# An attention, dense and expert kernel on one core: the first run's second tile begun before the ranks, running counts, logits in column groups

**Profile.** The page is one execution under the profiler, slowest core; times in us unless marked ns, Lnnn a source line. Parts: engine busy times, 40 slices in busy tenths (PEclk is TensorE's granted clock), DMA queues, the critical chain, the costliest instruction groups (busy, mean ns, idle before and its releaser), DMA issues. The chain is left out here.

```text
span 1097.0 us, 19584 instructions
## 1 busy us (share of the span) xinstructions
PE 1058.8 (97%) x6802; PEld 836.9 (76%) x6802; DVE 678.8 (62%) x1528; ACT 626.1 (57%) x1315; POOL 90.6 (8%) x134
## 2 busy tenths in 40 slices
PE   6889999999999899999999999999999999999994
PEld 2356666666666699999999999999987888888883
DVE  7967777677779697666756656758753352632320
ACT  6967777676768576656555556657631442622320
POOL 0000000000000000000100100101022331332211
PEclk9989999999999999999999999999998999999997
DMA  7762252343422440000000000201115351621110
GB/s 215 273 222 55 56 173 51 89 134 88 118 69 79 134 158 1 29 30 30 10 21 29 29 1 29 78 29 39 54 39 189 123 198 38 212 92 40 42 38 25
DMA packets 103348, 92.18 MB, mean 84 GB/s; under 512 B 63434, under 2 KB 75082, under 8 KB 103242
## 3 DMA queue, kind: packets, MB, share of 16 engines
q1 hardware_dynamic: 98010, 79.33, 23.1%
q0 software_dynamic: 4192, 11.07, 3.2%
q10 hardware_dynamic: 1056, 0.61, 0.2%
HBM read 66.19 MB, written 25.73 MB: 84 GB/s over the span
## 5 line engine op out<-in xcount | busy, mean ns | idle before, releaser
L1013 PE MATMUL score<-dl_xt,dl_weights 128*128 128x384 f32 x1152 | 220.6, 339 | 0.0
L1013 PEld LDWEIGHTS score<-dl_xt,dl_weights 128*128 128x128 f32 x1152 | 201.9, 188 | 5.0
L591 ACT ACTIVATE at_prob<-at_neg,at_negmax 128x576 f32<-128x576 f32 (+1 forms) x160 | 124.6, 779 | 52.6 <-DVE at_negmax L672 43.5
L1177 ACT ACTIVATE dl_val<-score 128x384 f32<-128x384 f32 x96 | 47.1, 491 | 145.6 <-PE score L1013 144.9
L1267 DVE SCALAR_TENSOR_TENSOR dl_sq<-dl_sq,dl_val 128x384 f32<-128x384 f32 x96 | 53.5, 557 | 111.4 <-ACT dl_sq L1179 111.2
L672 DVE CUSTOM_DVE_ANT_0 at_neg<-score,at_bias 128x576 f32<-128x576 f32 (+1 forms) x160 | 113.9, 748 | 6.4 <-PE score L421 6.0
L1792 PE MATMUL o_acc<-dl_weights,ex_ht_hi 128*128 128x512 f32 (+1 forms) x336 | 109.9, 408 | 4.2 <-issue 4.2
L1761 PE MATMUL score<-dl_weights,ex_xt_hi 128*128 128x512 f32 x336 | 107.3, 401 | 1.4 <-DVE ex_xt_lo L1883 1.4
L436 PE MATMUL o_acc<-at_prob_t,at_v_nat 128*64 128x512 f32 (+1 forms) x320 | 85.7, 616 | 0.6 <-DVE at_o_sb L700 0.6
L1476 POOL DMA_INDIRECT slot_dram<-slot_rows,slot_i x18 | 18.1, 1006 | 765.6 <-DVE slot_i L1348 761.1
L429 PEld LDWEIGHTS pt_b<-id_sb,at_prob 128*128 128x128 f32 (+1 forms) x320 | 32.4, 141 | 62.5 <-issue 48.7
(11 more groups left out here) (218 smaller groups left out, 2167.6 us busy)
## 6 DMA issues: line engine op xcount, KB each, us to landing
dl_raw<-in_moe_w SPq DMA_DIRECT2D x12, 1024.0 KB, 6.1
ex_raw_b<-in_moe_w SPq DMA_DIRECT2D x8, 1024.0 KB, 5.6
at_bias<-bias_dram SPq DMA_DIRECT2D x3, 2304.0 KB, 8.7
bias_dram<-at_prob SPq DMA_DIRECT2D x20, 288.0 KB, 3.0
at_v_nat<-in_v SPq DMA_DIRECT2D x16, 288.0 KB, 3.1
bias_dram<-at_rows_sb SPq DMA_DIRECT2D x16, 288.0 KB, 4.5
dl_x_nat<-x_dram SPq DMA_DIRECT2D x18, 256.0 KB, 3.3
x_dram<-dl_x_sb SPq DMA_DIRECT2D x6, 768.0 KB, 3.5
```

The source lines that it names most:

```text
L591: nc.scalar.activation(prob[n % 2][0:m, c, :], neg[c][n % 2][0:m, :], ACT.Exp, bias=negmax[c][n % 2][0:m, 0:1], scale=-1.0, accum_out=tota ...
L1013: last = nc.tensor.matmul(h_ps[m % NHB][:, 0:CN], w[f // KT][:, k, fc], x[c % 2][:, k, :], start=k == 0 and n == 0, stop=k == KT - 1 and n ...
L1177: nc.scalar.activation(val[m % 2][:, :], h, ACT.Square).then_inc(act_step, 1)
```

**Starting point.**

| what | value |
| --- | --- |
| time, median of 3 runs | 1099.4 us (1099.4 to 1099.6) |
| profiled execution, its own time | 1098.7 us |
| its span | 1097.0 us |
| TensorE busy (page, part 1) | 1058.8 us, 97% |
| VectorE / ScalarE busy | 678.8 us, 62% / 626.1 us, 57% |
| TensorE busy, 400 to 800 us | 400.0 of 400.0 us |
| TensorE idle, all of 400 us to the end, before work | 4.2 us (issue, L1792), 1.4 us (L1761), 0.3 us (L1091) |
| granted clock 816 to 818, 818 to 820, 820 to 828 us | 1.00, 0.61, 0.50 |
| VectorE's plan, L1397 to L1422 | 823.50 to 828.80 us |
| one expert tile in the steady state | 12.4 us, of which up-projection 5.5 and down-projection 5.7 |
| mean of one record of L1761 / L1792 | 401 / 408 ns |

**Task.**

```python
h = x @ w_in                       # 512 -> 2048
x = (h - np.tanh(h)) @ w_out       # 2048 -> 512
logits = x @ w_gate                # 8 experts
expert_idx = np.argmax(logits, axis=1)
probs = softmax(logits)            # gate_w: the chosen one's
for e in range(8):
    xe = x[expert_idx == e]
    out[expert_idx == e] = gate_w * (np.maximum(xe @ w1[e], 0) @ w2[e])   # 512 -> 1024 -> 512
```

**Modification.** It does these things. Each of a tile's four logits products goes to 32 partitions of its own in PSUM, with the gate's columns as the stationary operand and 128 tokens as columns; ScalarE copies the parts out, and one product for each tile with a constant 128 x 8 matrix (`pick`) adds them up. The counts of tokens seen are kept for each tile on VectorE, so that the ranks need two products instead of seven, and the counts one instead of four. In the last handover the second tile's rows are turned and its up-projection is done ahead of the last ranks. The third gather is issued ahead of the last chunk's scatter. Each down-projection is done in two halves, with a hidden turn of the next tile behind each, and the last one is written out in every branch with fixed weight slices.

```diff
...
+        N_CONSTS = 7
         X_PREP = {0: 0, 3: 1, 6: 2}
         X2_TURN = [{8: 0, 10: 1, 12: 2} if c < CHUNKS - 1 else {4: 0, 6: 1, 8: 2} for c in range(CHUNKS)]
-        CHOOSE = [FT + 1] * (CHUNKS - 2) + [12]
-        RANK = [FT + 3] * (CHUNKS - 2) + [13]
+        PARTS_READ = [FT - 1] * (CHUNKS - 2) + [11]
+        SUM = [FT] * (CHUNKS - 2) + [12]
...
+        def tokens_by(c):
+            return seen[:, c * CH % (2 * CH), :]
...
                 last.then_inc(x2_turned, 1)
             def logits(c, j):
+                pe.wait_ge(pick_set, 2)
                 for k in range(KT):
-                    last = nc.tensor.matmul(route[:, j * NE:(j + 1) * NE], x2_t[j][:, k, :], gate_sb[:, k, :],
-                                            start=k == 0, stop=k == KT - 1)
+                    gate = gate_sb[:, k:k + GROUP // NE, :].rearrange("p k e -> p (k e)")
+                    last = nc.tensor.matmul(route[k * GROUP:(k + 1) * GROUP, PARTS + j * P:PARTS + (j + 1) * P], gate,
+                                            x2_t[j][:, k, :], start=True, stop=True)
                 if j == CH - 1:
-                    last.then_inc(logits_done, 1)
+                    last.then_inc(parts_done, 1)
+            def sum_logits(c):
+                pe.wait_ge(parts_read, c + 1)
+                pe.wait_ge(pick_set, 2)
+                for j in range(CH):
+                    last = nc.tensor.matmul(route[:, j * NE:(j + 1) * NE], parts_sb[:, j * P:(j + 1) * P], pick[:, :],
+                                            start=True, stop=True)
+                last.then_inc(logits_done, 1)
             def ranks(c):
                 pe.wait_ge(chosen_done, c + 1)
-                pe.wait_ge(seen_set, c + 1)
+                pe.wait_ge(seen_set, c + 2)
                 out = route[:, RANKS:2 * RANKS]
                 nc.tensor.matmul(out, before_sb[:, :], chosen[:, :, :].rearrange("p j e -> p (j e)"), start=True, stop=False)
-                for j in range(CH):
-                    nc.tensor.matmul(out[:, j * NE:(j + 1) * NE], ones[:, :], seen[:, :], start=False, stop=False)
-                for j in range(1, CH):
-                    for i in range(j):
-                        last = nc.tensor.matmul(out[:, j * NE:(j + 1) * NE], ones[:, :], chosen[:, i, :],
-                                                start=False, stop=j == CH - 1 and i == j - 1)
-                last.then_inc(ranks_done, 1)
+                ahead = seen[:, c % 2 * CH:(c % 2 + 1) * CH, :].rearrange("p j e -> p (j e)")
+                nc.tensor.matmul(out, ones[:, :], ahead, start=False, stop=True).then_inc(ranks_done, 1)
             for m in range(SLOTS):
                 if m + 2 < SLOTS:
...
-                    if c == LATE - 1 and j == CH - 1:
+                    logits(c, j)
+                c = side(SUM, m)
+                if c is not None:
+                    if c == LATE - 1:
                         pe.wait_ge(seen_set, FULL_CHUNKS + 1)
-                        nc.tensor.matmul(route[:, SUMS], ones[:, :], seen[:, :], start=True, stop=True)
-                    logits(c, j)
+                        nc.tensor.matmul(route[:, SUMS], ones[:, :], tokens_by(FULL_CHUNKS), start=True, stop=True)
+                    sum_logits(c)
                 c = side(RANK, m)
                 if c is not None:
                     pe.wait_ge(ones_set, 1)
...
-            experts.turn_hidden(pe, 1)
-            ranks(LATE)
-            out = h_ps[2][:, 0:NE]
-            nc.tensor.matmul(out, ones[:, :], seen[:, :], start=True, stop=False)
-            for j in range(CH):
-                last = nc.tensor.matmul(out, ones[:, :], chosen[:, j, :], start=False, stop=j == CH - 1)
-            last.then_inc(counts_done, 1)
-            experts.tensor(pe)
+            def sum_last():
+                sum_logits(LATE)
+            def rank_last():
+                ranks(LATE)
+                out = h_ps[2][:, 0:NE]
+                nc.tensor.matmul(out, ones[:, :], tokens_by(CHUNKS), start=True, stop=True).then_inc(counts_done, 1)
+            experts.tensor(pe, sum_last, rank_last)
+            def read_parts(c):
+                act.wait_ge(parts_done, c + 1)
+                nc.scalar.activation(parts_sb, route[:, PARTS:PARTS + CN], ACT.Copy).then_inc(parts_read, 1)
...
+                c = side(PARTS_READ, m)
+                if c is not None:
+                    read_parts(c)
                 c = side(CHOOSE, m)
                 if c is not None:
                     act.wait_ge(diff_done, c + 1)
...
                 act.wait_ge(x2_turned, CH * LATE + j + 1)
                 nc.scalar.activation(x2_t[j][:, :, :].rearrange("p k t -> p (k t)"), x2_ps[j][:, :],
                                      ACT.Copy).then_inc(x2_copied, 1)
-            act.wait_ge(diff_done, CHUNKS)
-            nc.scalar.activation(expd[:, :, :], diff[:, :, :], ACT.Exp).then_inc(exp_done, 1)
-            experts.hidden_high(act, 1)
+            read_parts(LATE)
+            def weigh_last():
+                act.wait_ge(diff_done, CHUNKS)
+                nc.scalar.activation(expd[:, :, :], diff[:, :, :], ACT.Exp).then_inc(exp_done, 1)
+            experts.second_rows_high(act, weigh_last)
             experts.scalar(act)
         def vector(dve, experts):
...
-            def count_seen():
-                by_expert = chosen[:, :, :].rearrange("p j e -> p e j")
-                then(nc.vector.tensor_reduce(out=seen_new[:, :], in_=by_expert, op=ALU.add, axis=AX.X))
-                then(nc.vector.tensor_tensor(seen[:, :], seen[:, :], seen_new[:, :], ALU.add))
+            def count_seen(c):
+                dve.wait_ge(chosen_done, c + 1)
+                for j in range(CH):
+                    at = c * CH + j
+                    then(nc.vector.tensor_tensor(seen[:, (at + 1) % (2 * CH), :], seen[:, at % (2 * CH), :], chosen[:, j, :], ALU.add))
...
                     nc.vector.tensor_copy(rows_sb[:, :, 0], ids_sb[:, :])
+                    nc.vector.memset(gate_sb[:, KT:KT + GROUP // NE - 1, :], 0.0).then_inc(pick_set, 1)
+                    dve.wait_ge(id_in, 16)
+                    ident = id_sb[:, :]
+                    same = bass.AP(ident.tensor, ident.offset, [ident.ap[0], [1, NE], [GROUP, KT]])
+                    nc.vector.tensor_reduce(out=pick[:, :], in_=same, op=ALU.add, axis=AX.X).then_inc(pick_set, 1)
                 c = side(CHOOSE, m)
                 if c is not None:
                     if c == LATE - 1:
                         full_tiles()
                     choose(c)
+                    count_seen(c)
                     weigh(c)
                 c = side(PLACE, m)
                 if c is not None:
                     put(c)
-                    count_seen()
                 if m == FIRST_AT:
                     first_run()
                 if m in EXPERT_SPLIT:
...
             dve.wait_ge(x2_turned, CH * LATE + 2)
             nc.vector.tensor_copy(x2_t[1][:, :, :].rearrange("p k t -> p (k t)"), x2_ps[1][:, :]).then_inc(x2_copied_v, 1)
             experts.relu_low(dve, 0)
-            choose(LATE)
-            weigh(LATE)
-            experts.hidden_low(dve, 1)
-            put(LATE)
-            experts.second_rows_low(dve, make_plan)
+            def route_last():
+                choose(LATE)
+                count_seen(LATE)
+                weigh(LATE)
+                put(LATE)
+            experts.second_rows_low(dve, route_last, make_plan)
             experts.vector(dve)
         def gpsimd(pool, experts):
...
                 scatter(c)
             experts.first_gather(pool)
             full = experts.second_gather(pool)
-            for c in range(FULL_CHUNKS, CHUNKS):
+            for c in range(FULL_CHUNKS, LATE):
                 scatter(c)
+            experts.third_gather(pool, full)
+            scatter(LATE)
             experts.gpsimd(pool, full)
         return Dense(sync, tensor, scalar, vector, gpsimd, load_x, load_first_weights, turn_first_x, split_first_x_high,
...
             engine.sem_inc(passed, 1)
             return engine.value_load(ctl[0:1, 2 * NE + 2:2 * NE + 3], min_val=1, max_val=NE)
-        def tiles_of(engine, first_tile, next_tile, plan_known):
+        def tiles_of(engine, first_tile, next_tile, plan_known, begin=None, last_tile=None):
             full = full_tiles(engine)
             with engine.If(full > 1):
-                with engine.Fori(1, full) as i:
-                    next_tile(0, i)
+                if begin:
+                    begin(True)
+                    with engine.If(full > 2):
+                        with engine.Fori(2, full) as i:
+                            next_tile(0, i)
+                else:
+                    with engine.Fori(1, full) as i:
+                        next_tile(0, i)
+            if begin:
+                with engine.Else():
+                    begin(False)
             engine.sem_inc(passed, 1)
             runs = runs_of(engine)
```

(150 more changed lines are left out.)

49 lines of the change are left out of this document (23 added, 26 removed).

**Estimate beforehand.** TensorE was taken to bound the kernel where the change acts; gains of 6.5 (dense chunks), 7.3 (handover) and 6.9 us (tail) sum to 20.7 us, giving 1078.7 us; predicted 1079.0 us, range 1074.5 to 1085.5.

**Outcome.** The edit saved 1.5% of the run time.

The changed kernel takes 1081.6 us (median of 4 runs, 1081.1 to 1083.1), the kernel before 1099.4 us: a ratio of 0.985, with a 95% interval of 0.9836 to 0.9863. That is 17.8 us less; 20.4 us less were forecast.

What follows compares the result with a forecast made beforehand.

Steps and rivals of the forecast that it cites:

- TensorE is what bounds: Dense stage, handover to the experts and expert tiles: TensorE is busy without a gap, so every microsecond taken out counts.
- Dense chunks: Dense stage: cheaper logits and fewer ranks products, less the added summing products, save 1.3 us net five times, 6.5 us.
- The other way that was feared: Dense stage: VectorE's adds and ScalarE's copy delay activations, TensorE loses 4.2 us in five chunks, 1102 us; chance of slower 0.02.
- Handover: Last logits to third tile's up-projection: second tile's rows and up-projection go first, 25.3 us becomes 18, a gain of 7.3.
- Tail: Last down-projection: first half ready when it starts, no register; ScalarE starts at 1080.3 instead of 1087.18, gain 6.9 us.
- The reason that was given, the register: Last down-projection, which waited 2.67 us on issue: static slices need no register; part of a 6.9 us gain.
- The column groups as a mechanism: Logits: a tile's four products can run side by side; no gain would cost 5 us, full rate give 3 more.

**Why the prediction came out as it did.**

The main cause of the 17.8 us is that TensorE, which is busy nearly throughout, was freed at three places: 6.1 us in the dense stage by shorter routing products, 6.5 us in the handover to the experts (from the last chunk's logits to the third tile's up-projection), 6.0 us in the tail (from ScalarE's last but one read of a down-projection to its last). The first two are shown by parts put back; most of the tail's 6.0 us is not. 2.4 us were given back between the last two, and about 1.0 us of the difference between the profiled executions lies in front, where the code is the same. The gain hangs on one thing more than on all others: with the third tile's gather alone put back behind the last scatter, the kernel took 1097.6 us against 1098.6 before, a ratio of 0.9992. The handover was then 35.1 us long, 9.8 longer than in the kernel before, and used up the gain of the other places.

- **TensorE is what bounds.** Right in the dense stage, where every product put back showed in the time: the ranks and counts cost 6.8 us in all, the logits 5.0. In the changed kernel's handover VectorE's plan and the relu behind it became the limit: with the longer ranks and counts put back, TensorE had 1.8 us more to do and a stretch at half the clock, and the handover grew by 1.1 us, as much as the relu came later.
- **Dense chunks, forecast 6.5 us, from 1.6 us for a chunk's logits, 0.65 for the sums and 1.1 for the ranks.** 6.1 us in the profile. In this stage a tile's four logits products take about 0.46 us with the start between groups, 1.4 us a chunk instead of 2.4, and the sums 0.6. The ranks gave 1.0 us a chunk. A wait of 0.8 us for VectorE in the last chunk, which has its choice a slot later, took some back. The other way that was feared, a slot of 4.2 us lost to VectorE in every chunk, didn't come: from 390 us on this is the only wait for VectorE in the stage.
- **Handover, forecast 25.3 to 18 us.** It came to 18.8. The clock stayed at its upper level, as the sum assumed (granted clock 1.00 in every window from 806 to 826 us); with the old order it was 0.50 from 812 to 822 us, and with the longer ranks and counts it fell at 824 us (0.55 from 824 to 826). VectorE's plan took 5.3 us as forecast, but the wait for the relu was 1.9 us and not 1, as VectorE stood idle for 1.50 us between plan and relu. With the order put back and the gather left early, the kernel took 1086.0 us: 4.4 us for the order, known to about 1 us.
- **What the prediction left out: the gather.** Its sum took it for granted that the third tile's rows would be there. They are, as the gather goes out at 810.1 us and not at 825.9, as it did with the late gather. That the sum came out is thus owed to a part of the change that it gave no price. In the kernel before, the late gather cost next to nothing, since TensorE, slowed by long products and a clock of 0.5, wanted the rows at 831.8 us and they landed at 831.7. Faster products or a better order alone runs into it: with old order and late gather, but the shorter products, TensorE waited 6.0 us; with the new order and the late gather, 15.9 us.
- **Nothing was forecast between handover and tail; 2.4 us were lost.** The fourth tile's rows came 1.4 us late, and that tile took 14.0 us instead of 12.4. Their gather was issued at 824.7 us, right beside the 4 MB load of the next run's weights, and took 7.4 us where the one before it took 3.4. A hidden turn now stands among each tile's products and its result (0.4 us); this only moves the mark, and the tail is shorter by it. The rest, some 0.3 us over 18 tiles, wasn't tried.
- **Tail, forecast 6.9 us.** It gave 6.0, or 5.6 counted from the last tile's up-projection, and of the three forecast terms it was missed by most: the forecast had no wait on issue left, but TensorE still waited 1.43 us behind the last tile's turns, and so its end, and not the last tile's entries, was what ScalarE waited for. The reason that was given, the register, is the smaller part: with the last down-projection by a register again the first wait is 2.48 us, the tail 1.1 us longer and the kernel takes 1083.8 us, 2.2 more. What removed the rest, the second wait of 1.56 us and the half clock behind it, is not shown. The hidden turns' new place among the halves is one thing in the tail that no run took back. Loads of instructions are another: the profile has such DMA packets near these waits, in the kernel before 16 KB from 1076.3 to 1077.6 us, and no run tells whether a wait is for them.
- **The column groups as a mechanism.** In the last chunk the four products of each of three tiles, 24 records of 128 columns, took 0.86 us; they start 26 ns apart on the mean. The records of a hidden turn, of 128 columns too but with a stationary operand of 128 columns instead of 32, start 110 ns apart (four in 0.44 us). The Trainium skill, page "TensorE: Matmul & The Clock Gate", section "Measured speedup vs the span model", gives a speedup of 2.38 for three column tiles of 512 columns; by that rule the groups run side by side, and the trace agrees.

The single parts put back (9.7, 2.2, 5.0 and 6.8 us) sum to 23.7 us, more than the 17.8 us of the whole. One reason is in the records: with the old handover but the shorter products, TensorE waited 6.0 us for the third tile's rows, which it didn't in the kernel before, and the handover took 29.7 us, 4.4 more than there.

**What to carry to other kernels.**

Where TensorE waits for nothing, look for what lands just in time: in the kernel before, a gather landed less than 0.1 us ahead of its use, and with shorter products in front of it the wait was 6.0 us. Before an order is changed, follow the other queues, GpSimd's above all, and move the issue of the next tile's data along with it: the new order was 6.3 us slower than the old one as long as its gather stayed late, and 4.4 us faster once it went early. Put short dependent products between long ones rather than in a row.

**What the runs showed of the hardware.**

- A wait costs twice. With the late gather TensorE stood still for 15.9 us; the granted clock went to 0.50 at 822 us and was still 0.50 at 836 to 838 us, though TensorE had been busy again since 833. The up-projection and down-projection records there ran at half speed.
- A gather of 128 rows by GpSimd landed 3.4 us after its issue with little else in flight, and 7.1 and 7.4 us after it with 4 MB of weights being loaded (DMA share 1.0).
- The same code varied by 1 to 2 us between executions with the granted clock: by 1.1 us with 0.51 or 1.00 at 64 to 68 us, and by 1.6 us with 0.69 or 1.00 at 376 to 380 us, where the dense stage starts. So differences below 2 us between single executions say little, and the stretches have to be compared.
- The last down-projection, which follows its tile's turns at once, started after 1.3 to 1.4 us on issue in every kernel with fixed slices, and after 2.5 and 2.7 us with slices by a register. At the other run boundaries of the changed kernel no such wait is in the records.
